# A second dense matmul that gives its result with columns on the partitions, and the row turns, stores and a weight load moved behind the routing's first sums

**Trace summary.** The page is one execution under the profiler, slowest core; times in us unless marked ns, Lnnn a source line. Parts: engine busy times, 40 slices in busy tenths (PEclk is TensorE's granted clock), DMA queues, the critical chain, the costliest instruction groups (busy, mean ns, idle before and its releaser), DMA issues. The chain is left out here.

```text
span 859.9 us, 13167 instructions
## 1 busy us (share of the span) xinstructions
PE 789.1 (92%) x3962; PEld 603.9 (70%) x3963; DVE 423.0 (49%) x728; ACT 358.1 (42%) x616; POOL 340.8 (40%) x369
## 2 busy tenths in 40 slices
PE   4599998989999998999999999999679979999995
PEld 4476665756657656888788888888668757778774
DVE  4667787778778747554444354433441211121120
ACT  4566766666666655443323232222112213223221
POOL 5547548475667651000355666640054000000043
PEclk9699999999999999999999999999769999999998
DMA  8419585695948864330477788876876999400992
GB/s 197 147 37 316 212 282 199 224 290 208 329 176 303 311 218 128 98 98 1 147 248 240 265 261 279 277 264 268 323 251 184 438 433 424 194 0 21 418 407 81
DMA packets 79211, 197.71 MB, mean 230 GB/s; under 512 B 31551, under 2 KB 41791, under 8 KB 72002
## 3 DMA queue, kind: packets, MB, share of 16 engines
q1 hardware_dynamic: 73986, 121.71, 42.6%
q0 software_dynamic: 5184, 75.50, 22.1%
HBM read 123.78 MB, written 74.45 MB: 231 GB/s over the span
## 5 line engine op out<-in xcount | busy, mean ns | idle before, releaser
L365 ACT ACTIVATE probs<-probs,low 128x768 f32<-128x768 f32 x96 | 90.0, 938 | 72.8 <-DVE probs L490 72.5
L639 PEld LDWEIGHTS probs_turned_ps<-identity,probs 128*128 128x128 f32 x576 | 65.8, 141 | 77.0 <-issue 29.3
L975 PE MATMUL h_ps<-x_hi,ring 128*128 128x512 f32 x336 | 113.1, 397 | 0.0
L639 PE MATMUL probs_turned_ps<-identity,probs 128*128 128x128 f32 x576 | 100.1, 284 | 13.7 <-DVE probs_t L497 8.6
L490 DVE TENSOR_SCALAR_CACHE_REDUCE probs<-work_ps 128x768 f32<-128x768 f32 x96 | 91.2, 950 | 41.1 <-PE work_ps L574 38.9
L893 ACT ACTIVATE act_f<-act_f,scale_bias 128x512 f32<-128x512 f32 x48 | 39.2, 817 | 171.6 <-DVE act_f L947 171.6
L574 PE MATMUL work_ps<-k,q 128*128 128x384 f32 (+1 forms) x384 | 95.0, 373 | 11.2 <-DVE q L452 6.2
L304 POOL TENSOR_TENSOR w_parts<-w_raw,w_parts 128x1024 fp32r<-128x1024 f32 x42 | 99.9, 2378 | 7.7 <-POOL w_parts L301 7.7
L1342 DVE TENSOR_TENSOR in_place<-ht_ps,h_hi 128x512 fp32r<-128x512 f32 x32 | 22.1, 691 | 152.1 <-ACT h_hi L1229 152.1
L1411 PE MATMUL h_ps<-ring,xg_hi 128*128 x256 | 85.1, 414 | 6.4 <-DMA ring<-w_split 3.6
L798 POOL CAST ring<-attn_t 128x512 fp32r<-128x512 f32 x48 | 31.3, 653 | 142.7 <-DMA attn_t<-in_moe_w_dram 142.7
(11 more groups left out here) (190 smaller groups left out, 1318.0 us busy)
## 6 DMA issues: line engine op xcount, KB each, us to landing
ring<-w_split POOLq DMA_DIRECT2D x16, 4096.0 KB, 17.5
w_split<-w_parts SPq DMA_DIRECT2D x40, 1024.0 KB, 5.2
w_raw<-in_moe_w_dram SPq DMA_DIRECT2D x40, 512.0 KB, 6.1
attn_t<-in_moe_w_dram SPq DMA_DIRECT2D x48, 256.0 KB, 3.0
w_split<-ring SPq DMA_DIRECT2D x48, 256.0 KB, 2.0
w_split<-attn_t SPq DMA_DIRECT2D x48, 256.0 KB, 2.5
w_raw<-in_moe_w_in_dram SPq DMA_DIRECT2D x16, 256.0 KB, 2.8
w_raw<-in_moe_w_out_dram SPq DMA_DIRECT2D x16, 256.0 KB, 3.1
```

The costliest lines, as they stand in the source:

```text
L365: act.activation(probs[e][:, t, :], probs[e][:, t, :], ACT.Exp, bias=low[e][:, t:t + 1], scale=-1.0, accum_out=sums[e][:, t:t + 1]).then_i ...
L639: op = pe.transpose(pt[c][:, P * t:P * t + P], probs[e][:, 3 * c + t, P * block_no:P * block_no + P], identity[:])
L975: op = pe.matmul(h_ps[f % 2][:], weights(f, z)[:, 0, cols], x[:, a, :], start=a == 0 and (z, x) == (0, x_hi), stop=a == KD - 1 and z == 1)
```

**Timings so far.**

| what | value |
|---|---|
| time, median of 3 (lowest to highest) | 861.37 us (861.24 to 865.07) |
| the profiled execution's own time | 861.67 us |
| its span | 859.9 us |
| TensorE busy | 789.1 us, 92% of the span |
| last `down` matmul of the dense stage ends | about 606.6 us |
| first instruction of the routing on VectorE | 615.89 us |
| fourth weight load issued | 617.80 us |
| rows of the tiles known / first gather issued | 627.53 / 628.49 us |
| first and second gather of the 20: issue to issue | 1.42 us |
| first matmul of the first expert tile | 636.29 us |
| TensorE waits for weight loads from 598 us to the end | 3.6 us once (h_ps), 3.4 us in two (y_ps) |

**Reference program.**

```python
x = clustered_attention(q, k, v, centroids)          # 1536 x 512
h = x @ w_in                                         # 512 x 2048
x = (s * relu(h)**2 + b) @ w_out                     # 2048 x 512, "x2" below
logits = x @ w_gate                                  # 512 x 8
expert_idx = argmax(logits, axis=1)
gate_w = softmax(logits)[row, expert_idx]
for e in range(8):                                   # each token goes to one expert
    xe = x[expert_idx == e]
    out[expert_idx == e] = gate_w * (relu(xe @ w1[e]) @ w2[e])   # 512 x 1024, 1024 x 512
```

**Modification.** The operands of `down` change places, so that a bank of x2 holds 128 columns for 512 tokens. The gate's product then takes x2 as it is, without a turn, directly after a chunk's copy out of PSUM, and the copies of the first three banks start as each bank is complete. The rows that DRAM needs are made by turns of x2: for the first two chunks in the next chunk, for the last one in the experts stage, on TensorE behind the ranking matmuls, with copies on ScalarE and stores on SyncE there. The dense block ends without GpSimd's drain. The fourth weight load is issued after the first two gathers and no longer ahead of them. The attention's result, the staging area and the gathered rows share one area, and the last tile's loop is unrolled.

```diff
-        x2_t = stage[:].rearrange("p a (b c) -> p (a b) c", b=2)
+        x2_rows = stage[:].rearrange("p a (b c) -> p (a b) c", b=2)
...
-        block = ctx.enter_context(nc.Block())
+
+        block = ctx.enter_context(nc.Block(no_gpsimd_drain=True))
...
             def store(c):
                 for k in range(4):
-                    sp.wait_ge(x2_out, 4 * c + k + 1)
+                    sp.wait_ge(turned_copied, 4 * c + k + 1)
                     rows = slice(512 * c + P * k, 512 * c + P * k + P) if isinstance(c, int) \
                         else bass.ds(512 * c + P * k, P)
-                    sp.dma_start(x2_dram[rows, :], x2[:, k, :]).then_inc(x2_stored, 16)
...
-            store(0)
...
-                if m == 35:
-                    store(1)
-            store(2)
...
             def outputs(c, again):
-                act.wait_ge(x2_summed, NF * c + NF)
                 act.wait_ge(x_lo_done, KD)
                 if again:
-                    act.wait_ge(x2_stored, 64 * c + 16)
                     act.wait_ge(x2_turned, 4 * c + 1)
                 for k in range(4):
+                    if k < 3:
+                        act.wait_ge(x2_block, 3 * c + k + 1)
+                    else:
+                        act.wait_ge(x2_summed, NF * c + NF)
                     act.activation(x2[:, k, :], x2_ps[k][:], ACT.Copy).then_inc(x2_out, 1)
...
-                    dve.tensor_copy(x2_t[:, :, P * f:P * f + P], turn_ps[:]).then_inc(turned_copied, 1)
-                if f == 5:
+                    if f == 0:
+                        dve.wait_ge(x2_stored, 64 * c + 16)
+                    dve.tensor_copy(x2_rows[:, f, :], turn_ps[:]).then_inc(turned_copied, 1)
+                if f == 4:
...
-                    rows = slice(P * k, P * k + P)
+                    cols = slice(P * k, P * k + P)
                     for x, z in ((act_hi, 0), (act_hi, 1), (act_lo, 0)):
-                        op = pe.matmul(x2_ps[k][:], x[f % 3][:, rows], weights(f, z)[:, 1, :],
+                        op = pe.matmul(x2_ps[k][:], weights(f, z)[:, 1, cols], x[f % 3],
                                        start=f == 0 and (x, z) == (act_hi, 0), stop=f == NF - 1 and x is act_lo)
+                    if f == NF - 1 and k < 3:
+                        op.then_inc(x2_block, 1)
                 op.then_inc(x2_summed, 1)
...
-            def gate_step(c, f):
-                if f < 4:
-                    pe.wait_ge(x2_out, 4 * c + f + 1)
-                if 0 < f < 5:
-                    pe.wait_ge(turned_copied, 4 * c + f)
-                if f == 0 and later(c, 1):
+            def gate_logits(c):
+
+                pe.wait_ge(consts_in, 48)
+                if later(c, 1):
                     pe.wait_ge(logits_done, c)
-                if f < 4:
+                for k in range(4):
                     for a in range(KD):
-                        op = pe.transpose(turn_ps[:, a, :], x2[:, f, P * a:P * a + P], identity[:])
-                    op.then_inc(x2_turned, 1)
-                if 0 < f < 5:
-
-                    pe.wait_ge(consts_in, 48)
-                    k = f - 1
-                    for a in range(KD):
-                        op = pe.matmul(logit_ps[:, E * k:E * k + E], x2_t[:, a, P * k:P * k + P], gate[:, a, :],
+                        if k == 0:
+                            pe.wait_ge(x2_out, 4 * c + a + 1)
+                        op = pe.matmul(logit_ps[:, E * k:E * k + E], x2[:, a, P * k:P * k + P], gate[:, a, :],
                                        start=a == 0, stop=a == KD - 1)
-                    if k == 3:
-                        op.then_inc(logits_ready, 1)
+                op.then_inc(logits_ready, 1)
+
+            def rows_step(c, k):
+
+                if later(4 * c + k, 1):
+                    pe.wait_ge(turned_copied, 4 * c + k)
+                for a in range(KD):
+                    op = pe.transpose(turn_ps[:, a, :], x2[:, a, P * k:P * k + P], identity[:])
+                op.then_inc(x2_turned, 1)
...
+                    if later(c, 1) and f == 0:
+                        gate_logits(c - 1)
+                    if later(c, 1) and f < 4:
+                        rows_step(c - 1, f)
 
             all_chunks(pe, chunk)
-            for f in range(5):
-                gate_step(NC - 1, f)
+            gate_logits(NC - 1)
...
+        x2 = xT[:, :, 0:512]
+        x2_rows = xT[:, :, 1024:1536]
...
+        rows_turned_ps = [turn_ps, ht_ps[0], ht_ps[1], y_ps[1][:].rearrange("p (a c) -> p a c", a=KD)]
...
+            with engine.If(T_MAX - 1 < total):
+                tile(T_MAX - 1, 0, T_MAX // 2)
...
+                sp.wait_ge(x2_rowed, k + 1)
+                at = 1 + N - 512 + P * k
+                sp.dma_start(x2_dram[at:at + P, :], x2_rows[:, k, :]).then_inc(x2_stored, 16)
...
             pool.wait_ge(x2_stored, 16 * N // P + 16)
-            pool.wait_ge(w_loaded[1], 16)
-            pool.dma_start(ring[:, 3 * SLOT:4 * SLOT], w_split[1, 1]).then_inc(w_loaded[1], 16)
             pool.wait_ge(row_zero, 16)
             pool.wait_ge(rows_known, 1)
 
...
                 pool.sem_inc(x_there, 1)
 
             for t in range(T_MAX + 1):
+                if t == 2:
+                    pool.wait_ge(w_loaded[1], 16)
+                    pool.dma_start(ring[:, 3 * SLOT:4 * SLOT], w_split[1, 1]).then_inc(w_loaded[1], 16)
                 if t >= 4:
                     landed(t - 4)
                 pool.indirect_dma_start(xg[:, DM * t:DM * t + DM] if t else x_at[0][:], None, x2_dram[:, :],
...
+                act.wait_ge(x2_turned, k + 1)
+                act.activation(x2_rows[:, k, :].rearrange("p (a c) -> p a c", a=KD), rows_turned_ps[k][:],
+                               ACT.Copy).then_inc(x2_rowed, 1)
...
             op.then_inc(ranked, 1)
+            for k in range(4):
+                for a in range(KD):
+                    op = pe.transpose(rows_turned_ps[k][:, a, :], x2[:, a, P * k:P * k + P], identity[:])
+                op.then_inc(x2_turned, 1)
             pe.wait_ge(valued, 1)
...
             pe.wait_ge(valued, 4)
+            pe.wait_ge(x2_rowed, 4)
```

More of the change, by code:

```diff
@@ L725, in dense_mlp @@
 def dense_mlp(nc, consts, tables, made, ring, w2, w_split, w_loaded, x2_stored, stage, w_parts, staged, w_in_out, xT,
-              s, b, w_gate, x2_dram, logits):
+              act_f, s, b, w_gate, x2_dram, logits):
     identity, ones = consts
@@ L753, in dense_mlp @@
         x_lo = sbuf("x_lo", [P, KD, 512], F32R)
-        act_f = sbuf("act_f", [P, 3, 512])
         act_hi = [spare[1][:, x, :] for x in range(2)] + [sbuf("act_hi2", [P, 512], F32R)[:]]
@@ L768, in dense_mlp @@
         (consts_in, w_hi_done, w_lo_done, x_hi_done, x_lo_done, h_ready, squared, act_done, act_hi_done,
-         act_lo_done, x2_summed, x2_out, x2_turned, turned_copied,
+         act_lo_done, x2_summed, x2_block, x2_out, x2_turned, turned_copied,
          logits_ready, logits_done, relued, w2_hi_done, w2_lo_done) = [sem(x) for x in (
              "consts_in", "w_hi_done", "w_lo_done", "x_hi_done", "x_lo_done", "h_ready", "squared",
-             "act_done", "act_hi_done", "act_lo_done", "x2_summed", "x2_out", "x2_turned",
+             "act_done", "act_hi_done", "act_lo_done", "x2_summed", "x2_block", "x2_out", "x2_turned",
              "turned_copied", "logits_ready2", "logits_done", "relued", "w2_hi_done", "w2_lo_done")]
@@ L823, in store @@
                 for k in range(4):
-                    sp.wait_ge(x2_out, 4 * c + k + 1)
+                    sp.wait_ge(turned_copied, 4 * c + k + 1)
                     rows = slice(512 * c + P * k, 512 * c + P * k + P) if isinstance(c, int) \
                         else bass.ds(512 * c + P * k, P)
-                    sp.dma_start(x2_dram[rows, :], x2[:, k, :]).then_inc(x2_stored, 16)
+                    sp.dma_start(x2_dram[rows, :], x2_rows[:, k, :]).then_inc(x2_stored, 16)
             def load_w2(m):
@@ L851, in _ @@
                     load_w2(m + 2)
-                if m == 35:
-                    store(1)
-            store(2)
+                if m in (11, 43):
+                    store(m // 43)
         @block.scalar
@@ L952, in chunk @@
                         weights_lo(f + AHEAD)
-                    if later(c, 1) and 1 <= f <= 6:
+                    if later(c, 1) and 1 <= f <= 5:
                         gate_step(c - 1, f - 1)
@@ L957, in _ @@
             all_chunks(dve, chunk)
-            for f in range(6):
-                gate_step(NC - 1, f)
+            gate_step(NC - 1, 4)
         @block.tensor
@@ L1020, in chunk @@
                     down(c, f)
-                    if later(c, 1) and f < 5:
-                        gate_step(c - 1, f)
+                    if later(c, 1) and f == 0:
+                        gate_logits(c - 1)
+                    if later(c, 1) and f < 4:
+                        rows_step(c - 1, f)
             all_chunks(pe, chunk)
-            for f in range(5):
-                gate_step(NC - 1, f)
```

(22 more changed lines are left out.)

**After the run.** The edit cost 0.94% of the run time.

The changed kernel took 872.53 us (median of 4, 869.32 to 873.70) against 861.66 us before (median of 4); the ratio is 1.0094 with a 95% interval of 1.0071 to 1.0117. Run once more, with the last of the experiments, it took 874.07 us against 864.75 us, ratio 1.0100 (1.0069 to 1.0132). It is slower by about 1%.

What follows compares the result with a forecast made beforehand. Weight loads in an in-order queue were taken to set the pace, the seam's 5 us becoming longer waits; 861.4 + 1.5, with a little given back at the end, made 862.6 us, range 858.0 to 865.0.

Steps and rivals of the forecast that it cites:

- the seam: From the dense layer to the experts: turns leave the serial chain; first gather at about 622.8 us, 5.7 us earlier.
- the weight queue: Weight loads, served in order, move with the seventh gather, as does TensorE's release at 703.81 us; 1.5 us added.
- the price of the fourth load's new place: Seventh gather waits for the third, behind the load; issued about 2 us later than the 636.51 us before.
- the fourth load: Ahead of the third gather: issued at about 625.5 us, needs about 12.9 us; third gather lands near 638.7 us.
- the shorter chain: Before the routing: copies overlap `down`, about 2 us of gate products and a copy remain; routing some 6 us earlier.
- the shorter loop at the end: The loop at the kernel's end, shortened by the change: gives a little time back, no figure stated.
- The rival that fell: Gathers pass the load in the queue: weight chain starts 5 us earlier, about 856.5 us; over 0.5% faster given 0.15.

Runs made afterwards that it cites:

- the last of the experiments: Changed kernel with the fourth load behind the last gather and the gate's products spread over four steps; 863.45 us against 864.75 us before, ratio 0.9982.

**Why the prediction was wrong.**

The prediction said that the time would hardly move (862.6 us, 858 to 865): the seam, from the end of the dense layer to the first gather, would become 5.7 us shorter, and the weight queue would take that back with 1.5 us more. The queue did take it, and more; with a second loss that was not foreseen the kernel became about 1% slower (872.53 against 861.66 us, ratio 1.0094). The step that failed is the price of the fourth load's new place: the seventh gather was to come about 2 us later than before, and it came 7.7 us later. Of the 5.5 us that were missing, 2.7 us are a load that was sized too short, and 2.8 us come from a dense layer that grew longer, which stood in the sum at nothing.

**The main cause.** The fourth weight load of 4 MB was moved from a stretch in which its queue had little else to carry into the one in which that queue sets the pace. Ahead of the gathers it was issued at 617.80 us, and GpSimd issued nothing more until 628.49 us, while VectorE and TensorE worked out the routing; it landed 14.0 us after its issue, so that its end lay beside the first gathers, and these landed in at most 4.9 us all the same. Behind the first two gathers it goes out at 628.31 us, the third gather lands only after it, the seventh waits 9.84 us for the third (at most four are under way), and every weight load behind the gathers follows. From the first gather to the moment at which TensorE gets the last of the early weights that it waits for, the kernel took 75.6 us before and 85.9 us after. The load's new place put alone into the old kernel took it from 864.62 to 874.48 us, with 87.1 us for this stretch; the load put ahead of all gathers in the changed kernel brought the stretch back to 75.4 us.

**Right: the seam is shorter, and the end does not see it.** The prediction wanted the first gather about 5.7 us earlier by the shorter chain. Counted from the end of the second matmul it came 16.14 us later instead of 21.88 us, so 5.7 us were won, 5.0 us of them up to the logits (8.8 us before, 3.8 us after). It also read rightly that the weight loads decide the time after the seam: from the end of TensorE's last wait for early weights, near 704 us before and 711.5 us after, 155.8 and 156.1 us remain. So the shorter loop at the end, from which the prediction hoped for a little, gave nothing that shows.

**Mis-sized: the fourth load.** The prediction gave the load 12.9 us, the time of one that stood first in the queue, and the seventh gather a delay of about 2 us (2.2 us by its own times, of which its sum used 1.5). It landed 14.3 us after its issue, behind two gathers and with others behind it, and the seventh gather was issued 15.9 us after the load, 7.7 us later than before. This load had taken 14.0 us in its old place too, so the longer time stood in the trace of the kernel before. Of the 7.7 us, 2.2 us were forecast and 2.7 us are this (15.9 instead of 13.2 us); the other 2.8 us are that the load went out at 628.31 us and not at 625.5 us, for the reason that follows. The Trainium skill's page "DMA: Bandwidth & Descriptors", under "Anatomy of one DMA — SWDGE (gpsimd) path", gives a fit for one transfer issued from GpSimd, about 2.0 us plus its bytes at 436 GB/s; worked out for 4 MB this is an estimate of about 11.6 us. No weight load in any profile here landed that soon after its issue (12.4 us at the least); loads back to back came 9.72 us apart (692.05 - 682.33). The same page, under "SWDGE vs HWDGE vs iDMA", says that only one queue is allocated for transfers issued from GpSimd, and the gathers' wait behind the load agrees.

**Missed: the dense layer became longer.** The prediction's sum had no term for the dense layer's new form. Between the last split of dense weights and the first gather the change should have saved about 5.3 us (239.1 to 233.8 us, as measured with the gate's products spread over four steps); it saved 1.5 us. All gate products of a chunk now stand in one block, 3.63 us of matmuls with 8 columns, and behind it the granted clock fell to 0.52 to 0.63 for about 4 us; the turn behind the block and VectorE's copy of it came later, and TensorE waited for VectorE 2.0 us in three places, where 0.5 us in one place was seen before. Spread over four steps, the same products left the clock at 1.00, and the kernel took 866.91 us instead of 874.07 us. The fall is not the same in every run: none, one or two falls were seen in four profiles with the block. From the last split of dense weights to the end of the second matmul these took 218.8 us without a fall, 221.3 and 221.5 us with one and 224.3 us with two, and 216.8 us with the products in steps (217.3 us before the change). So the clock is only part of the loss: in these profiles, of which one shows no fall and one shows two, the block costs about 2 us without a fall, and each fall 2.4 to 3.0 us more. The Trainium skill's page "TensorE: Matmul & The Clock Gate", Part 1, says that the clock is set by how busy the array has been, and that the point at which it rises varies from run to run. Here it is a fall that varies, and ahead of it TensorE's records, whose ends are modelled, show no idle time.

**The rival that fell.** The prediction's way to a gain was that the gathers pass the load in the queue. They did not: landing took at most 4.9 us before, and up to 14.1 us behind the load.

**The sum, in the profiled runs:** the work up to the last split of dense weights was 1.3 us shorter, the seam gave 5.3 us, the gate block took 3.8 us, the load's place 10.2 us, the rest 0.3 us; -1.3 - 5.3 + 3.8 + 10.2 + 0.3 = 7.7 us, the difference of the spans. The 1.3 us say little: in two profiles of the changed kernel that point came at 388.06 and 392.55 us. The profiled execution was also the fastest of its four, so the sum does not cover all of the 10.9 us between the medians; what the slower executions lost was not resolved.

**What stays open.** With both losses undone, the load behind the last gather and the gate's products in steps, the kernel took 863.45 us against 864.75 us before: most of the seam's gain is still spent on the load's passage. No place tried for the load was free in the changed kernel: ahead of all gathers it held up the row stores, and the seam took 22.9 us instead of 16.7 us. The load put behind the last gather and the spread products gave 7.3 and 7.2 us singly and 10.6 us together; why the medians do not add up, while the stretches of the profiles do, was not settled.

**What to carry to other kernels.**

Before moving a large transfer to let small urgent ones pass, look at what its queue does at both places: here it left a stretch in which the queue had little else to carry for the one where the queue sets the pace. The small transfers issued behind the 4 MB one on the same queue waited for all of it here, so count what has to follow them (every later gather, and then every weight load). And many narrow matmuls put in one block can cost more than the same matmuls spread among wide ones: here about 2 us in a profile without a clock fall, and 2.4 to 3.0 us more with each fall of the clock behind the block.

**What the runs showed of the hardware that was not expected.**

- The granted clock fell to its lower level behind 3.63 us of back-to-back matmuls with 8 columns, although the records, whose ends are modelled, show TensorE busy in all of that time; the same products in groups of 0.96 us between wide matmuls left it at 1.00.
- Whether it falls varies between executions of one kernel: with the block, no fall was seen in one profile, one fall in two and two in one.
- Row stores of 256 KB beside a 4 MB load on another queue were slow: with the load put ahead of all gathers they landed 7.8 to 8.4 us after their issue, against 2.0 us in the changed kernel, and the first gather, which waited for them, went out at 634.17 us.
